# First expert tile built on TensorE from place matrices for its last four blocks, and first expert weights split during retention's last blocks

## The chip, the cores and the metric

The kernel runs on one core of one Trainium2 chip. The metric is the device time of one execution in microseconds; the kernel before was run three times, and the profile is of one more execution.

## What is computed

Three layers run one after the other on two sequences of 768 tokens with 512 features: a retention layer, a layer that routes each token to one of eight experts, and a mixture of four attention heads. The part around the change is the hand-over from the first to the second:

```python
def _moe_ref(x, w_gate, w_local, w1, w2):
    for b in range(B):
        prev_e = -1
        for s in range(S):
            fresh_e = int(np.argmax(logits[b, s]))
            if s == 0 or local_gate[b, s] < 0.5:
                e = fresh_e
            else:
                e = prev_e if prev_e >= 0 else fresh_e
            prev_e = e
            ...
            h = np.maximum(x[b, s] @ w1[e], 0.0)
            out[b, s] = p[e] * (h @ w2[e])
```

Here x is the output of the retention layer, `logits` are its products with the gate weights, and p is their softmax. An expert's first matrix is 512 x 1024, its second 1024 x 512.

## The kernel before

**Retention** works through NB = 12 blocks of 128 tokens, 0 to 11. For each block TensorE makes the scores, the outputs and the state; `rows_and_gates` (L1202) turns the output into token rows and multiplies it with the gate weights, `token_rows` (L573, ScalarE) copies the rows to `xrow`, and VectorE chooses experts in `fresh_choice` (L816). The blocks are routed in seven groups, `GROUPS`: five of two blocks and then blocks 10 and 11 alone. For a group, TensorE turns the choices (`turn_fresh`, L1210), ScalarE copies one half (`kept`, L581), VectorE counts the places by scans (`count_places`, L849), TensorE brings the places back to token order (`turn_places`, L1221), and VectorE reads them (`read_places`, L868) as whole numbers into `posi`. Group 5 is block 10 and group 6 is block 11.

**The hand-over.** GpSimd writes each block's rows with an indirect transfer (L471, the "scatter") into the DRAM tensor `tokens_by_expert`, where each expert has a region and each token its slot. When all twelve scatters have landed, the SP queue loads the first 256 slots of expert 0 into `xr` (L427), then writes zeros behind the rows of the first two experts (the "pads", L431), and then starts the loads of the second weight matrix (L416, named `raw<-in_w`, as those of the first at L412 are). All of these are issued by one queue, in this order. Ahead of them the same queue has issued the four loads of expert 0's first matrix and seven transfers of 480 KB that clear `outputs_by_expert` (L424).

**The experts** take tiles of TILE = 240 tokens. All products are made from high and low parts: ScalarE rounds a matrix from `raw` to `w1h` or `w2h` (`hi`, L617, the instruction at L620), VectorE subtracts it from `raw` to give `w1l` or `w2l` (`lo`, L936, L942), a quarter q at a time, and the tile is turned on TensorE (`turn_tile`, L1270, L1275) and split likewise (`tile_hi`, L624 and L627; `tile_lo`, L944 and L948). Stage one of a tile is 96 matmuls (L1298 to L1300) into banks 0 to 3, then comes the turn of the next tile, then stage two (L1313 to L1315). Before its first matmul stage two waits for `w2l` and for the first part of `hl` (L1001). VectorE makes `hl` behind all four quarters of `w2l`, and ScalarE makes `hh` (L664) behind all four quarters of `w2h`.

**Order.** Each engine's program is written out by hand; an engine works its own list in order and waits on semaphores. Between the last routing steps TensorE has idle products, `keep_clock` (L1249, L1252): two, two, and then BUSY = 16 behind the counts.

## Time and profile before

| | us |
|---|---|
| median of three runs | 427.59 |
| lowest, highest | 426.57, 428.21 |
| the profiled execution | 429.89 |
| its span, from the first instruction to the last | 428.3 |
| TensorE busy, share of the span | 405.4, 95% |
| VectorE, ScalarE, GpSimd busy | 250.4, 229.8, 77.6 |

The sum of a change is made against the span, and the difference is then put on the median. A row of a timeline has the start in us, the duration, the engine (PE is TensorE, DVE VectorE, ACT ScalarE, POOL GpSimd, SPq the queue of SyncE), the line, the operation, what it writes and reads, and a count where like instructions follow each other. In brackets stands the idle time before it and what ended it. The granted clock of TensorE was 1.00 in the whole span, which is its level of 2.4 GHz.

### The profile page before, as it was taken

The page shows a single profiled execution, that of the slowest core. Times are in us where ns is not written, and L with a number is a line of the kernel's source. Part 1 is how long each engine was busy: PE and PEld are TensorE (multiplying, and loading weights), DVE is VectorE, ACT ScalarE, POOL GpSimd, SP SyncE. Part 2 cuts the span into 40 slices and gives each one's busy share as a digit, 9 for nine tenths or more (in the row PEclk, how much of TensorE's full clock was granted, in tenths as well). Part 3 has the DMA queues.
Part 4 walks back from the last instruction along what each step waited for, and adds up shares of the span by engine and source line. Part 5 has one row for each costly group of instructions (what it writes and reads, how often), then busy time and mean ns, then how long its engine had stood idle before and what let it go on. Part 6 is the DMA issues. An engine that isn't in the chain of part 4 may idle for free.

```text
span 428.3 us, 9665 instructions
## 1 busy us (share of the span) xinstructions
PE 405.4 (95%) x3284; PEld 359.2 (84%) x3285; DVE 250.4 (58%) x488; ACT 229.8 (54%) x505; POOL 77.6 (18%) x99
## 2 busy tenths in 40 slices
PE   6998996999999999999999999899999899999986
PEld 5887874898989898999999897699778789988775
DVE  1576778876665657474646454446877332686740
ACT  4866664255646455464646363244766452476643
POOL 1012112011010101010000002610597200044330
PEclk9999999999999999999999999999999999999999
DMA  7968698699676767686757922624100030220003
GB/s 261 369 200 284 217 394 294 236 322 360 247 271 219 275 237 263 218 281 250 242 214 262 351 93 60 207 75 110 39 0 2 3 139 9 77 70 0 0 0 147
DMA packets 32522, 78.15 MB, mean 182 GB/s; under 512 B 3881, under 2 KB 4009, under 8 KB 32497
## 3 DMA queue, kind: packets, MB, share of 16 engines
q1 hardware_dynamic: 25953, 59.40, 40.3%
q0 software_dynamic: 4080, 14.16, 9.9%
q10 hardware_dynamic: 2464, 4.27, 2.7%
q8 instruction: 14, 0.23, 0.2%
q14 instruction: 11, 0.09, 0.1%
HBM read 56.29 MB, written 18.38 MB: 174 GB/s over the span
## 4 chain that ended last, share of the span: by engine, by line
PE 82%; DVE 6%; issue 3%; ACT 3%; DMA 3%; another core or an unknown queue 1%; SPq 1%; POOL 1%; ACTq 0%; DVEq 0%; POOLq 0%
PE bank L1298 7%; PE bank L1300 7%; PE bank L1299 7%; PE bank L1314 6%; PE bank L1315 6%; PE bank L1313 6%; PE bank L1423 5%; PE bank L1406 5%; PE bank L1388 3%; PE bank L1361 3%; PE bank L1360 3%; PE bank L1362 3%; PE bank L1392 2%; PE bank L1275 2%; PE bank L1252 2%
## 5 line engine op out<-in xcount | busy, mean ns | idle before, releaser
L1298 PE MATMUL bank<-xh,w1h 128*128 128x240 f32 x256 | 70.2, 274 | 0.6 <-DVE xl L948 0.6
L1300 PE MATMUL bank<-xh,w1l 128*128 128x240 f32 x256 | 70.1, 274 | 0.0
L1299 PE MATMUL bank<-xl,w1h 128*128 128x240 f32 x256 | 70.1, 274 | 0.0
L942 DVE TENSOR_TENSOR w2l<-raw,w2h 128x1024 fp32r<-128x1024 f32 x32 | 37.1, 1220 | 42.4 <-ACT w2h L620 42.4
L620 ACT ACTIVATE w2h<-raw 128x1024 fp32r<-128x1024 f32 x32 | 31.6, 1050 | 49.3 <-PE bank L1315 44.4
L1313 PE MATMUL bank<-w2h,hh 128*128 128x512 f32 x128 | 50.5, 395 | 0.0
L1315 PE MATMUL bank<-w2h,hl 128*128 128x512 f32 x128 | 49.9, 390 | 0.0
L1314 PE MATMUL bank<-w2l,hh 128*128 128x512 f32 x128 | 49.9, 390 | 0.0
L535 POOL TENSOR_SCALAR att<-att,stat,mixw 128x128 f32<-128x128 f32 (+5 forms) x48 | 33.9, 715 | 87.6 <-DVE stat L1109 87.6
L1298 PEld LDWEIGHTS bank<-xh,w1h 128*128 128x128 f32 x256 | 48.6, 190 | 1.3 <-DVE xl L948 1.0
L1299 PEld LDWEIGHTS bank<-xl,w1h 128*128 128x128 f32 x256 | 48.6, 190 | 0.3
L1300 PEld LDWEIGHTS bank<-xh,w1l 128*128 128x128 f32 x256 | 48.6, 190 | 0.0
L942 DVE TENSOR_TENSOR w1l<-raw,w1h 128x1024 fp32r<-128x1024 f32 x32 | 37.1, 1218 | 0.5
L1101 DVE TENSOR_REDUCE stat<-bank 128x1 f32<-128x128 f32 (+5 forms) x48 | 29.3, 622 | 11.0 <-PE bank L1392 10.3
L726 ACT ACTIVATE att<-bank,stat 128x128 f32<-128x128 f32 (+5 forms) x48 | 30.4, 634 | 10.0 <-DVE stat L1101 9.7
L1001 DVE SCALAR_TENSOR_TENSOR hl<-bank,hh 128x480 fp32r<-128x480 f32 x32 | 20.1, 655 | 25.5 <-ACT hh L664 25.5
L620 ACT ACTIVATE w1h<-raw 128x1024 fp32r<-128x1024 f32 x32 | 31.6, 1066 | 0.8 <-DMA raw<-in_w 0.8
L1406 PE MATMUL bank<-cst,att 128*128 128x128 f32 x168 | 26.9, 277 | 5.3 <-ACT attT L738 3.5
L479 POOL DMA_DIRECT2D xr<-tokens_by_expert x8 | 5.8, 722 | 143.6 <-PE bank L1275 133.3
L664 ACT ACTIVATE hh<-bank 128x480 fp32r<-128x480 f32 x32 | 17.3, 570 | 24.1 <-PE bank L1300 19.4
L1315 PEld LDWEIGHTS bank<-w2h,hl 128*128 128x128 f32 x128 | 24.0, 188 | 5.0
L1314 PEld LDWEIGHTS bank<-w2l,hh 128*128 128x128 f32 x128 | 24.1, 188 | 4.8
(172 smaller groups left out, 872.7 us busy)
## 6 DMA issues: line engine op xcount, KB each, us to landing
raw<-in_w SPq DMA_DIRECT2D x64, 512.0 KB, 5.5
xr<-tokens_by_expert POOLq DMA_DIRECT2D x8, 512.0 KB, 4.1
tokens_by_expert<-zero POOLq DMA_DIRECT2D x7, 512.0 KB, 5.6
outputs_by_expert<-zero SPq DMA_DIRECT2D x7, 480.0 KB
kt_in<-in_kT SPq DMA_DIRECT2D x12, 256.0 KB, 4.4
q_in<-in_qT SPq DMA_DIRECT2D x12, 256.0 KB, 3.1
out<-osb SPq DMA_DIRECT2D x12, 256.0 KB, 2.0
v_in<-in_vR SPq DMA_DIRECT2D x11, 256.0 KB, 3.8
```

What stands on the lines that cost most here:

```text
L535: pool.tensor_scalar(att_rows(n), att_rows(n), stat[:, qb, 6 + par:7 + par], mixw[:, qb, e:e + 1], ALU.mult, ALU.mult).then_inc(att_ready, 1)
L620: act.activation(dst, raw[:, q, :], ACT.Copy).then_inc(w_hi, 1)
L726: act.activation(att_rows(n), scores_psum(n, (qb + 1) * P), ACT.Exp, bias=stat[:, qb, par:par + 1], accum_out=stat[:, qb, 2 + par:3 + par] ...
L942: dve.tensor_tensor(part(low), raw[:, q, :], part(high).bitcast(F32), ALU.subtract).then_inc(w_lo, 1)
L1101: dve.reduce_max(stat[:, qb, par:par + 1], psum, AX.X, negate=True).then_inc(rowmax_ready, 1)
L1298: pe.matmul(to, w1h[:, dc, at], xh[:, dc, 0:TILE], start=(dc == 0), stop=False)
L1299: pe.matmul(to, w1h[:, dc, at], xl[:, dc, 0:TILE], start=False, stop=False)
L1300: last = pe.matmul(to, w1l[:, dc, at], xh[:, dc, 0:TILE], start=False, stop=(dc == DC - 1))
L1313: pe.matmul(to, hh[:, fb, at], w2h[:, fb, :], start=(fb == 0), stop=False)
L1314: pe.matmul(to, hh[:, fb, at], w2l[:, fb, :], start=False, stop=False)
L1315: last = pe.matmul(to, hl[:, fb, at], w2h[:, fb, :], start=False, stop=(fb == FB - 1))
L1406: last = pe.transpose(bank[:, to, i * P:(i + 1) * P], att_rows(n)[:, kb * P:(kb + 1) * P], ident)
```

## The change

Three things are changed.

1. **The first tile.** The SP queue loads `xr` as soon as the scatters of blocks 0 to 7 have landed. TensorE turns these rows straight into banks 0 and 1, and the rows of blocks 8 to 11 are added there by products: for each block and each quarter of the features, 128 rows of `xrow` against a 128 x 240 matrix `hot`, which is 1 where the token's place is that slot. GpSimd makes `hot` of blocks 8 and 9, VectorE those of 10 and 11, by comparing a row of slot numbers (`slots`, a new load of 120 KB ahead of the clearing transfers) with the places. The 20 idle products between the routing steps and behind the counts are gone; the turn and the sixteen products stand in their place.
2. **The first weights.** ScalarE rounds quarters 0 and 1 in the turn of block 10 and quarters 2 and 3 behind the loop, between its last routing steps. The low parts are made by GpSimd and no longer by VectorE.
3. **The scatters of blocks 8 to 11** stand on GpSimd behind that work and behind a wait for the first tile's load. The SP queue waits for them between the load of `xr` and the pads.

Core of the diff:

```diff
-BUSY = 16
...
+HOT = 4
...
+    small[:, C_SLOT:C_SLOT + TILE] = np.arange(TILE)[None, :] + 1
...
+            sp.dma_start(slots[:, :], small[:, C_SLOT:C_N]).then_inc(slots_in, 16)
...
-            for s in range(XRING):
-                sp.wait_ge(scattered[s], 16 * NB // XRING)
+            for j in range(NB - HOT):
+                sp.wait_ge(scattered[j], 16)
...
             sp.dma_start(xr[:, :, :], rows(xs, 0, TW).rearrange("(a p) n -> p a n", p=P)).then_inc(first_tile_in, 16)
+            for j in range(NB - HOT, NB):
+                sp.wait_ge(scattered[j], 16)
             sp.wait_ge(pads_ready, 1)
...
+            def first_w1_low(q):
+                pool.wait_ge(w_hi, q + 1)
+                pool.tensor_tensor(w1l[:, q, :], raw[:, q, :], w1h[:, q, :].bitcast(F32), ALU.subtract).then_inc(w_lo, 1)
+
             for g, (a, z) in enumerate(GROUPS):
+                if a == NB - HOT:
+                    for q in range(3):
+                        first_w1_low(q)
+                    pool.wait_ge(slots_in, 16)
+                    pool.wait_ge(places_read, g + 1)
+                    for j in range(a, z):
+                        pool.tensor_scalar(hot[:, j - a, :], slots[:, :], places[:, j, 0:1], None,
+                                           ALU.is_equal).then_inc(hot_early, 1)
+                    first_w1_low(3)
+                    pool.wait_ge(first_tile_in, 16)
                 pool.wait_ge(pos_ready, g + 1)
...
-            pool.wait_ge(first_tile_in, 16)
+            for j in range(NB):
+                pool.wait_ge(scattered[j], 16)
...
+                if i == NB - 2:
+                    hi(0, 0, w1h, 0)
+                    hi(0, 1, w1h, 0)
                 if i % C < C - 1:
                     decay_state(i)
+            hi(0, 2, w1h, 0)
             kept(len(GROUPS) - 2)
+            hi(0, 3, w1h, 0)
...
-            for q in range(4):
-                hi(0, q, w1h, 0)
...
+            def hot_rows(j, place):
+                dve.tensor_scalar(hot[:, j - (NB - HOT), :], slots[:, :], place, None, ALU.is_equal).then_inc(hot_late, 1)
+
             def read_places(g):
                 a, z = GROUPS[g]
                 at = bank[:, 7, HP * HD:HP * HD + (z - a) * (E + 1)].rearrange("p (j n) -> p j n", n=E + 1)
                 dve.wait_ge(places_done, g + 1)
+                if z == NB:
+                    hot_rows(a, at[:, 0, 0:1])
...
+            dve.wait_ge(slots_in, 16)
+            dve.wait_ge(places_read, last)
+            hot_rows(NB - 2, places[:, NB - 2, 0:1])
             read_places(last)
...
-            for q in range(4):
-                lo(0, q, w1h, w1l, 0)
-            tile_lo(0)
+            tile_lo(0, 0)
+            dve.wait_ge(w_lo, 4)
...
+            def first_turned(dc):
+                return bank[:, dc // 2, dc % 2 * TW:(dc % 2 + 1) * TW]
+
+            def turn_first_rows():
+                pe.wait_ge(first_tile_in, 16)
+                for dc in range(DC):
+                    for th in range(TH):
+                        pe.matmul(first_turned(dc)[:, th * P:(th + 1) * P], xr[:, th, dc * P:(dc + 1) * P], ident,
+                                  start=(dc % 2 == 0 and th == 0), stop=False, is_transpose=True, skip_group_check=True)
+
+            def add_hot(j, dcs):
+                k = j - (NB - HOT)
+                pe.wait_ge(xrow_ready, j + 1)
+                if k < 2:
+                    pe.wait_ge(hot_early, k + 1)
+                else:
+                    pe.wait_ge(hot_late, k - 1)
+                for dc in dcs:
+                    last = pe.matmul(first_turned(dc)[:, 0:TILE], xrow[:, j, dc * P:(dc + 1) * P], hot[:, k, :],
+                                     start=False, stop=(j == NB - 1), skip_group_check=True)
+                    if j == NB - 1 and dc % 2:
+                        last.then_inc(tileT_done, 1)
+
             turn_fresh(last_g - 1)
             turn_places(last_g - 2)
             rows_and_gates(NB - 1)
-            keep_clock(2)
+            turn_first_rows()
+            add_hot(NB - 4, (0, 1))
             turn_fresh(last_g)
             turn_places(last_g - 1)
-            keep_clock(2)
+            add_hot(NB - 4, (2, 3))
+            add_hot(NB - 3, (0, 1))
             turn_places(last_g)
...
-            keep_clock(BUSY)
-            pe.wait_ge(first_tile_in, 16)
-            turn_tile()
+            add_hot(NB - 3, (2, 3))
+            add_hot(NB - 2, range(DC))
+            add_hot(NB - 1, range(DC))
             pe.wait_ge(route_ready, 1)
             pe.wait_ge(delta_ready, 1)
```

TensorE at the end of retention. The names are what is written and read: `fr` choices, `post` places to be turned, `cst` constants. Before:

```order
L1206 MATMUL bank<-row_gate,xT 128x137 x3
L1252 MATMUL bank<-cst 128x256 x2
L1218 MATMUL bank<-cst,fr 8x128 [waits sel_ready,keepT_ready,fresh_ready]
L1218 MATMUL bank<-cst,fr 8x128
L1228 MATMUL bank<-cst,post 128x9 [waits places_read,state_ready,pos_ready,post_ready]
L1252 MATMUL bank<-cst 128x256 x2
L1228 MATMUL bank<-cst,post 128x9 [waits places_read,state_ready,pos_ready,post_ready]
L1266 MATMUL bank<-cst,seq_count 1x8 [waits cnt_ready,seq_counted]
L1267 MATMUL bank<-cst,cnt 1x8
L1252 MATMUL bank<-cst 128x256 x16
L1275 MATMUL bank<-cst,xr 128x128 [waits first_tile_in]
```

The same place now:

```order
L1239 MATMUL bank<-row_gate,xT 128x137 x3
L1295 MATMUL bank<-cst,xr 128x128 [waits first_tile_in]
L1295 MATMUL bank<-cst,xr 128x128 x7
L1306 MATMUL bank<-hot,xrow 128x240 [waits hot_early,xrow_ready]
L1306 MATMUL bank<-hot,xrow 128x240
L1251 MATMUL bank<-cst,fr 8x128 [waits sel_ready,keepT_ready,fresh_ready]
L1251 MATMUL bank<-cst,fr 8x128
L1261 MATMUL bank<-cst,post 128x9 [waits places_read,state_ready,pos_ready,post_ready]
L1306 MATMUL bank<-hot,xrow 128x240 [waits hot_early,xrow_ready]
L1306 MATMUL bank<-hot,xrow 128x240
L1306 MATMUL bank<-hot,xrow 128x240 [waits hot_early,xrow_ready]
L1306 MATMUL bank<-hot,xrow 128x240
```

The wait for `first_tile_in`, which stood behind all routing steps, now stands ahead of the turn of block 11's choices.

GpSimd behind the scatter of block 7, now:

```order
L477 TENSOR_TENSOR w1l<-raw,w1h 128x1024 [waits w_hi] x3
L486 TENSOR_SCALAR hot<-slots,places 128x240 [waits places_read,slots_in]
L486 TENSOR_SCALAR hot<-slots,places 128x240
L477 TENSOR_TENSOR w1l<-raw,w1h 128x1024 [waits w_hi]
L493 DMA tokens_by_expert<-xrow,posi 14336x512 [waits xrow_ready,pos_ready,first_tile_in]
L493 DMA tokens_by_expert<-xrow,posi 14336x512 [waits xrow_ready]
L493 DMA tokens_by_expert<-xrow,posi 14336x512 [waits xrow_ready,pos_ready] x2
```

Before, the four scatters followed the eight others with nothing between. The last four have moved behind six computing instructions and the tile's load.

## Rows read from the trace of the kernel before

**Rows 1.** Chain that ended last, hand-over: start us, us, what
```profile
75.04 7.10 PE bank L1252 x32
84.98 0.37 PE bank L1298
96.00 0.87 PE bank L1275 x8
96.87 0.24 PE bank L1313
```

**Rows 2.** Timeline, TensorE, 66 to 86 us
```profile
69.38 1.21 PE L1206 MATMUL bank<-row_gate,xT 128*128 128x137 f32 x8
...
72.20 0.38 PE L1218 MATMUL bank<-cst,fr 128*8 128x128 f32 x2 [0.76 <-DVE fr L841]
...
74.48 0.39 PE L1228 MATMUL bank<-cst,post 8*128 8x9 f32 x2 [0.52 <-DVE post L865]
...
81.98 1.04 PE L1275 MATMUL bank<-cst,xr 128*128 128x128 f32 x8
```

**Rows 3.** Timeline, queue of SyncE, 51 to 84 us
```profile
51.75 2.10 SPq L412 DMA_DIRECT2D raw<-in_w  x4
53.89 3.54 SPq L424 DMA_DIRECT2D outputs_by_expert<-zero  x7
78.34 0.42 SPq L427 DMA_DIRECT2D xr<-tokens_by_expert  x1
80.27 1.54 SPq L431 DMA_DIRECT2D tokens_by_expert<-zero  x2
```

**Rows 4.** Timeline, GpSimd, 61 to 77 us
```profile
61.22 0.96 POOL L471 DMA_INDIRECT tokens_by_expert<-xrow,posi  x1 [8.70 <-DVE posi L872]
62.49 0.96 POOL L471 DMA_INDIRECT tokens_by_expert<-xrow,posi  x1 [0.30 <-issue]
...
75.34 0.95 POOL L471 DMA_INDIRECT tokens_by_expert<-xrow,posi  x1 [1.01 <-DVE posi L872]
```

**Rows 5.** Landing of the scatter issued at 61.2
```profile
DMA to landing us min/median/max: 8.9/8.9/8.9
```

**Rows 6.** Landing of the last scatter (2.9) and of the load L427 (3.5)
```profile
DMA to landing us min/median/max: 2.9/3.2/3.5
```

**Rows 7.** Landing of the tile load that GpSimd issues at 86.6
```profile
xr<-tokens_by_expert POOLq DMA_DIRECT2D x1, 512.0 KB, 7.0
```

**Rows 8.** Landing of the four loads L412 issued at 51.7 to 53.4
```profile
DMA to landing us min/median/max: 5.4/6.5/7.2
```

**Rows 9.** Busy by 2 us stretches: five engines, PEclk, DMA share, GB/s
```profile
72.00:74.00 2.00, 1.76 (x8) 1.06 (x8) 1.18 (x5) 1.38 (x3) 0.70 (x2) 1.00 0.73 266
74.00:76.00 2.00, 1.52 (x11) 1.35 (x12) 1.35 (x10) 2.00 (x3) 0.99 (x2) 1.00 0.38 145
```

**Rows 10.** Timeline, ScalarE, 64 to 77 us
```profile
64.49 1.06 ACT L569 ACTIVATE state<-state_sum,lead 128x64 f32<-128x64 f32 x4 [2.47 <-DVE state_sum L807]
...
68.00 0.27 ACT L586 ACTIVATE keepT<-bank 8x128 f32<-8x128 f32 x1 [1.69 <-PE bank L1218]
...
72.80 3.88 ACT L620 ACTIVATE w1h<-raw 128x1024 fp32r<-128x1024 f32 x4
```

**Rows 11.** Timeline, ScalarE, the last quarter of w2h
```profile
93.39 1.06 ACT L620 ACTIVATE w2h<-raw 128x1024 fp32r<-128x1024 f32 x1 [1.60 <-DMA raw<-in_w]
```

**Rows 12.** Timeline, VectorE, 74 to 98 us
```profile
74.90 0.16 DVE L872 TENSOR_SCALAR posi<-bank 128x1 int32<-128x1 f32 x1 [0.48 <-PE bank L1228]
...
95.63 2.35 DVE L1001 SCALAR_TENSOR_TENSOR hl<-bank,hh 128x480 fp32r<-128x480 f32 x4
```

**Rows 13.** Groups by line and shape, GpSimd: busy us, mean ns, idle
```profile
L541 POOL TENSOR_SCALAR x<-x,p_all 128x512 f32<-128x512 f32 x6 | 9.4, 1562 | 0.0
...
L535 POOL TENSOR_SCALAR att<-att,stat,mixw 128x768 f32<-128x768 f32 x8 | 7.8, 982 | 5.4 <-DVE stat L1109 5.4
...
L535 POOL TENSOR_SCALAR att<-att,stat,mixw 128x256 f32<-128x256 f32 x8 | 4.4, 554 | 5.7 <-DVE stat L1109 5.7
```

More of the change, by code:

```diff
@@ L63 @@
 C_ID2 = C_HALVES + TH * MAXH
-C_N = C_ID2 + P + HD
+C_SLOT = C_ID2 + P + HD
+C_N = C_SLOT + TILE
 L_CAUSAL, L_KD, L_CG = 0, P, P + H
@@ L131, in sem @@
             return ctx.enter_context(nc.semaphore(name))
-        cst = sb("cst", [P, C_N])
+        cst = sb("cst", [P, C_SLOT])
         ident = cst[:, C_ID:C_ID + P]
@@ L183, in build_kernel @@
         zero = sb("zero", [P, 2 * D])
+        slots = sb("slots", [P, TILE])
+        hot = sb("hot", [P, HOT, TILE])
         table_warm = sb("table_warm", [E, 1])
@@ L400, in _ @@
             sp.dma_start(ydec[:, :], decay[:, L_N:]).then_inc(ydec_in, 16)
-            sp.dma_start(cst[:, :], small).then_inc(small_in, 16)
+            sp.dma_start(cst[:, :], small[:, 0:C_SLOT]).then_inc(small_in, 16)
             by_pair = wgate.rearrange("(m a p) e -> p a m e", p=P, a=2)
@@ L603, in _, with hi @@
             decay_state(0)
+            def hi(e, q, into, second):
+                act.wait_ge(raw_in[q], 32 * e + 16 * second + 16)
+                dst = into[:, 2 * q:2 * q + 2, :].rearrange("p a n -> p (a n)") if second else into[:, q, :]
+                act.activation(dst, raw[:, q, :], ACT.Copy).then_inc(w_hi, 1)
             for i in range(1, NB):
@@ L609, in _, with tile_hi @@
                     decay_values(i + 1)
+                if i == NB - 2:
+                    hi(0, 0, w1h, 0)
+                    hi(0, 1, w1h, 0)
                 if i % C < C - 1:
                     decay_state(i)
+            hi(0, 2, w1h, 0)
             kept(len(GROUPS) - 2)
+            hi(0, 3, w1h, 0)
             token_rows(NB - 1)
             kept(len(GROUPS) - 1)
-            def hi(e, q, into, second):
-                act.wait_ge(raw_in[q], 32 * e + 16 * second + 16)
-                dst = into[:, 2 * q:2 * q + 2, :].rearrange("p a n -> p (a n)") if second else into[:, q, :]
-                act.activation(dst, raw[:, q, :], ACT.Copy).then_inc(w_hi, 1)
-            for q in range(4):
-                hi(0, q, w1h, 0)
-            def tile_hi(g):
+            def tile_hi(g, turned=4):
                 for j in range(2):
                     act.wait_ge(tileT_done, 2 * g + j + 1)
-                    act.activation(xh[:, 2 * j:2 * j + 2, :].rearrange("p a n -> p (a n)"), bank[:, 4 + j, :],
+                    act.activation(xh[:, 2 * j:2 * j + 2, :].rearrange("p a n -> p (a n)"), bank[:, turned + j, :],
                                    ACT.Copy).then_inc(xh_ready, 1)
@@ L642, in tile_out @@
                     act.dma_start(rows(ys, row, live), ysb[0:live, th, :]).then_inc(ey_stored[th], 16)
+            tile_hi(0, 0)
             act.wait_ge(route_ready, 1)
-            tile_hi(0)
             act.wait_ge(prob_step, 1)
@@ L942, in lo, with tile_lo @@
                 dve.tensor_tensor(part(low), raw[:, q, :], part(high).bitcast(F32), ALU.subtract).then_inc(w_lo, 1)
-            def tile_lo(g):
+            def tile_lo(g, turned=4):
                 for j in range(2):
@@ L947, in tile_lo @@
                     dve.wait_ge(xh_ready, 2 * g + j + 1)
-                    dve.tensor_tensor(part(xl), bank[:, 4 + j, :], part(xh).bitcast(F32), ALU.subtract).then_inc(xl_ready, 1)
+                    dve.tensor_tensor(part(xl), bank[:, turned + j, :], part(xh).bitcast(F32), ALU.subtract).then_inc(xl_ready, 1)
             dve.tensor_copy(seq_row[:, 0:1], bank[0:1, 6, 2 * E - 1:2 * E]).then_inc(seq_step, 1)
-            for q in range(4):
-                lo(0, q, w1h, w1l, 0)
-            tile_lo(0)
+            tile_lo(0, 0)
+            dve.wait_ge(w_lo, 4)
             def prob_link(ins, n):
@@ L1251, in keep_clock @@
                 for _ in range(n):
-                    pe.matmul(bank[:, 0, 0:2 * P], ident, cst[:, 0:2 * P], start=True, stop=True)
+                    pe.matmul(bank[:, 2, 0:2 * P], ident, cst[:, 0:2 * P], start=True, stop=True)
             last_g = len(GROUPS) - 1
+            def first_turned(dc):
[18 more added lines that the diff above has]
+                        last.then_inc(tileT_done, 1)
             turn_fresh(last_g - 1)
```

1 line of the change is left out of this document (added).

## Prediction, made before the changed kernel was run

> **What bounds the kernel now.** I read the chain that ended last first, over the hand-over. It runs on TensorE's idle products until 82.1, then through the turn and split of the first tile, and stage one of the experts begins at 84.98, ends at 96.00, and stage two begins at 96.87 behind the next tile's turn [rows 1]. The idle products are only a cover. TensorE's timeline shows what is under them: the turn starts at 81.98 [rows 2], when the load of `xr` issued at 78.34 [rows 3] is back (3.5 us, [rows 6]). So the first matmul of the experts hangs on the last scatter (issued 75.34, [rows 4], landed 2.9 us later, [rows 6]) and on the load behind it.
>
> A second chain starts at the same scatter. The SP queue issues the pads at 80.27, and only behind them the loads of the second matrix [rows 3]. ScalarE rounds the last quarter from 93.39 to 94.45 [rows 11], VectorE subtracts, and its first `hl` begins at 95.63 and takes a quarter of 2.35, so that it ends at about 96.3 [rows 12]. Stage two begins at 96.87 [rows 1]. The slack of this second chain is 0.58 us. What the change gains in front of stage one counts only as far as this chain moves too; and what this chain loses beyond 0.58 us is lost.
>
> **When is the early load back?** It waits for the scatters of blocks 6 and 7, issued at 61.22 and 62.49 [rows 4]. At that time the queue is full: the loads of the first matrix from 51.75, and from 53.89 the seven clearing transfers [rows 3]. The scatter of block 6 needed 8.9 us to land [rows 5], until 70.1. For block 7 the trace gives no landing; with the same 8.9 us it lands at 71.4. The load is issued at 71.5 at the earliest. It stands in the SP queue behind the clearing transfers and the new 120 KB, and the DMA engines are 0.73 busy from 72 to 74 and 0.38 from 74 to 76 [rows 9], from which I read that the clearing ends near 74. Bounds for this load are 3.5 us (quiet, [rows 6]) and 7.0 us (full, [rows 7]): back at 75.0 or at 78.5. I take 75.3, near the quiet end, because the busy share is falling.
>
> **The wait on TensorE.** The wait for this load stands ahead of the turn of block 11's choices. TensorE is done with the rows of block 11 at 70.6 (69.38 + 1.21, [rows 2]) and idle until 75.3. Then come the turn, 0.87 [rows 1], and two products of block 8. Sixteen idle products of 256 columns took 7.10 us [rows 1], 0.444 each; one of 240 columns costs 0.42, two 0.84. Block 11's choices are turned at 77.0 and no longer at 72.20 [rows 2]: +4.8. Before, their places were read at 74.90 [rows 12], 2.7 us later. Now four products (1.68) stand in between; they end at 79.5, while the places would be ready to turn at 79.3 (74.48 + 4.8, [rows 2]): +0.2. VectorE makes the row matrix of block 11 ahead of `posi`. No row shows this; a quarter of 2.35 us for 480 columns [rows 12] gives some 0.3 for 240, the small operation there 0.16, and I take 0.35. Block 10's matrix fits in the 0.48 that VectorE is idle there [rows 12]. The places are read at 74.90 + 4.8 + 0.2 + 0.35 = 80.25.
>
> **The second chain then.** GpSimd issues a scatter 0.44 after the places (75.34 less 74.90), so at 80.7, and it lands at 83.6. From the issue of L427, which ended at 78.76, to the first pad were 1.5 us [rows 3]; this stays, as the queue must still read the pad's address. The first pad goes out at 85.1 and not at 80.27: +4.85. The pads and the four loads behind them are the same transfers, so the last quarter is rounded 4.85 later. Stage two is held until 0.58 less: +4.3.
>
> **Stage one.** Behind the places (79.9) and the counts (0.4) ten products remain, 4.2 us: the tile is complete at 84.5, against 83.0 before (81.98 + 1.04, [rows 2]): +1.5. Stage one starts at 86.5, ends at 97.5, the next turn at 98.4; stage two could start there and waits until 101.2. So this part lies inside the other.
>
> **Moves that I cost at nothing.** ScalarE's first two roundings (0.97 each, 3.88 / 4) fill the 2.47 idle ahead of the state of block 10, and the third the 1.69 ahead of `keepT` [rows 10]; the loads issued until 53.85 need at most 7.2 us [rows 8], so they are there by 61.1. Without this cover they would cost up to 2 us in retention; but TensorE's wait until 75.3 would hide that too. VectorE no longer makes the low parts; it then waits for the tile, so nothing is gained at the end. GpSimd: four subtractions of 1024 columns. Nearest rows are one input with 512 columns, 1.56, and 768 columns, 0.98 [rows 13]; the bounds are 1.2 and 3.1 us each. With 3.1 three are done at 72.8, two row matrices of 0.55 (256 columns, [rows 13]) at 73.9, the fourth at 77.0. Three scatters at 1.27 each before the last one at 80.7 ask for a start by 76.9. So up to the upper bound it costs nothing.
>
> The Trainium skill (GPSIMD Engine Reference, section 3.1) gives 4497 ns for such a subtraction's kin, a two-input addition of 2048 columns; half of it, an estimate from that page, is 2.25 us, and by it GpSimd would be ready at 73.6 and the sum the same. No row here shows a two-input operation on GpSimd.
>
> **Sum:** +4.3 us at stage two, all of it late behind one load. After it TensorE is busy without a gap, and the next first matrix is not needed before the second stage is through, so nothing is given back. The span goes from 428.3 to 432.6, the profiled execution from 429.89 to 434.2, the median from 427.59 to 431.9.
>
> **Rivals.**
> (a) *The early load is early enough.* If the scatters of blocks 6 and 7 land in 2.9 to 5 us and not 8.9, or the load passes the clearing, it is back by 70.6 and TensorE doesn't wait. Block 11's choices are turned at 72.3, the pads go out at about 80.3, and stage two gains some 0.5: 427.1. Each us by which the load is back before 75.3 takes 1 us off; it decides at 71.0, where the sum is zero, and at 73.1 it is 0.5%. For it: a quiet landing takes 2.9. Against it: 8.9 was measured for just this transfer. To be faster by over 0.5% it needs more: the pads and second-matrix loads, 13.1 us from 80.27 to 93.39, would have to shrink by 2 us and more, up to the 3.2 us by which stage one would then begin earlier: 424.4.
> (b) *TensorE's clock falls.* Before, the granted clock was 1.00 (2.4 GHz) in every stretch, with idle products in the waits. Now there are 4.7 us idle at 70.6 and some 3 us at 98.4. If the clock goes to 1.2 GHz, the turn, the two and the four products ahead of the last places (0.87 + 0.84 + 1.68) take twice as long: +3.4, 435.3; in both waits about 437.5. Against it: the rows show no fall to measure. The Trainium skill (TensorE: Matmul & The Clock Gate, section "HAM oscillation") says that long idle gaps bring the half clock; by it this rival would be the forecast, 435.3, and as no row here bears it out I leave it at a quarter.
> (c) *GpSimd is slower than its rows*, say 3.6 us a subtraction where it shares with VectorE: four times 0.5 more, +2, 434.
>
> **Chances.** Forecast 0.43, its own range 430.0 to 433.5 (load back between 73.5 and 77); (b) 0.25; (c) 0.07; (a) 0.25, of which 0.08 with the second-matrix loads shorter too. A measurement of this kernel can tell about 0.5%, 2.1 us, from no change: faster 0.08, same 0.17, slower 0.75. The range runs from (a)'s 427.1 to 437.5, both waits at the low clock; beyond it lie the 0.08 below and about as much above, where the load needs 7.0 us and the clock falls too.
>
> **What would show it.** In the changed kernel: TensorE idle from about 70.6 to 75.3 ahead of the turn of `xr`; the last scatter at 80.7 and not 75.34; the pads near 85; first expert matmul near 86.5; a gap ahead of stage two, ended by VectorE's `hl`. Wrong, if TensorE doesn't wait ahead of the turn, if the second-matrix loads are issued before 82, or if the granted clock is below 1.00.

## The result, and the profile after it

| | before | changed |
|---|---|---|
| median of the runs, us | 427.9 (4 runs, 426.57 to 429.70) | 437.04 (4 runs, 435.68 to 438.06) |
| ratio, 95% interval | | 1.0219 (1.0178 to 1.0261) |
| the profiled execution, its span, us | 429.89, 428.3 | 435.68, 434.1 |
| granted clock, mean of the span | 1.00 | 0.988 |

The change makes the kernel 9.1 us slower, where 4.3 us were forecast. Ratios leave out executions over 1.5% above the fastest of the same kernel, which only the first of the three combinations below had. The profiled execution is the fastest of the four, with a granted clock of 0.988 where the other three have 0.980 and take 436.76 to 438.06 us. The loss lies in the hand-over. Timeline of TensorE in the changed kernel, where [rows 2] stand before (L1251 turns choices, L1261 places, L1239 are the rows of block 11, L1295 is the turn of `xr`, L1306 the products with the place matrices, L1371 stage two):

```profile
69.81 0.58 PE L1251 MATMUL bank<-cst,fr 128*8 128x128 f32 x2 [5.55 <-DVE sel L881]
71.00 1.02 PE L1261 MATMUL bank<-cst,post 8*128 8x9 f32 x4 [0.61 <-DVE post L891]
...
74.33 1.51 PE L1295 MATMUL bank<-cst,xr 128*128 128x128 f32 x8 [0.19 <-DMA xr<-tokens_by_expert]
...
77.89 0.38 PE L1251 MATMUL bank<-cst,fr 128*8 128x128 f32 x2 [1.23 <-DVE fr L867]
...
102.68 0.79 PE L1371 MATMUL bank<-w2h,hh 128*128 128x512 f32 x1 [3.02 <-DVE hl L1034]
```

The wait of the forecast is nearly absent: 0.19 us ahead of the turn of `xr`. In its place TensorE waits 5.55 us, two steps earlier, for VectorE's `sel`. What VectorE did then, and what GpSimd did (the low parts L477, then the last scatter L493), is in their timelines:

```profile
62.22 5.88 DVE L851 SCALAR_TENSOR_TENSOR fresh<-logits,cst 128x1 f32<-128x1 f32 x1
...
74.41 2.27 DVE L851 SCALAR_TENSOR_TENSOR fresh<-logits,cst 128x1 f32<-128x1 f32 x1
...
101.98 2.34 DVE L1034 SCALAR_TENSOR_TENSOR hl<-bank,hh 128x480 fp32r<-128x480 f32 x4
```

```profile
61.12 6.97 POOL L477 TENSOR_TENSOR w1l<-raw,w1h 128x1024 fp32r<-128x1024 f32 x3
...
74.31 2.35 POOL L477 TENSOR_TENSOR w1l<-raw,w1h 128x1024 fp32r<-128x1024 f32 x1
...
81.44 0.96 POOL L493 DMA_INDIRECT tokens_by_expert<-xrow,posi  x1 [0.94 <-DVE posi L903]
```

A step of one number per partition takes 5.88 us. It ends at 68.10; GpSimd's third subtraction ends at 68.09 (61.12 + 6.97). The next such step takes 2.27 and ends at 76.68; the fourth subtraction ends at 76.66. The reading is that VectorE was held until GpSimd was through; the experiments test it. The second hold reaches TensorE too: it waits 1.23 us for the choices of block 11 (77.89), behind the turn of `xr` and two products. The queue of SyncE (the tile's load, the pads, the second matrix), which answers to [rows 3]:

```profile
70.44 0.42 SPq L433 DMA_DIRECT2D xr<-tokens_by_expert  x1
85.76 1.53 SPq L439 DMA_DIRECT2D tokens_by_expert<-zero  x2
87.65 2.39 SPq L421 DMA_DIRECT2D raw<-in_w  x4
```

And the clock, which was 1.00 in all of before (stretches of 2 us with the busy time and count of PE, PE's loads, VectorE, ScalarE and GpSimd, then the granted clock, the DMA share and GB/s, as in [rows 9]):

```profile
68.00:70.00 2.00, 0.18 (x2) 0.12 (x2) 1.86 (x8) 0.00 (x0) 0.08 (x1) 0.60 0.93 330
...
72.00:74.00 2.00, 2.00 (x9) 1.82 (x8) 1.46 (x5) 0.00 (x0) 1.51 (x2) 0.50 0.66 252
74.00:76.00 2.00, 1.81 (x11) 1.66 (x11) 1.78 (x2) 0.60 (x1) 2.00 (x2) 0.69 0.01 4
...
102.00:104.00 2.00, 1.32 (x3) 1.12 (x4) 2.00 (x5) 2.00 (x5) 0.56 (x1) 0.63 0.91 307
104.00:106.00 2.00, 2.00 (x6) 1.52 (x6) 2.00 (x4) 2.00 (x3) 0.00 (x0) 0.51 0.75 190
```

The clock falls to 0.50, that is 1.2 GHz, within the 5.55 us without work, and again at the end of the 3.02 us ahead of stage two. For these two waits the trace agrees with the Trainium skill (TensorE: Matmul & The Clock Gate, "HAM oscillation"), by which idle gaps of TensorE bring the half clock; its rule stood in the prediction as a rival. Two runs below don't follow the length of the wait: one falls behind waits of 0.62 and 0.81 us, one doesn't behind 3.16.

### The profile page after: what moved, and what is told of

The parts are those of the page before. It is cut to its first block, busy times and chain, and to the rows that moved or that the text cites. A ratio compares the mean times of both kernels' runs of the same rounds, so it can differ in the third digit from the quotient of the medians.

```text
span 434.1 us, 9668 instructions
## 1 busy us (share of the span) xinstructions
PE 407.8 (94%) x3276; PEld 360.9 (83%) x3277; DVE 254.9 (59%) x486; ACT 229.7 (53%) x505; POOL 89.2 (21%) x105
## 4 chain that ended last, share of the span: by engine, by line
PE 79%; DVE 7%; DMA 4%; issue 4%; ACT 2%; POOL 2%; SPq 1%; DVEq 0%; ACTq 0%; POOLq 0%
PE bank L1371 7%; PE bank L1373 6%; PE bank L1372 6%; PE bank L1358 6%; PE bank L1357 6%; PE bank L1356 6%; PE bank L1481 5%; PE bank L1464 5%; PE bank L1446 3%; PE bank L1418 3%; PE bank L1419 3%; PE bank L1420 3%; PE bank L1450 2%; DMA raw<-in_w 2%; PE bank L1192 2%
## 5 line engine op out<-in xcount | busy, mean ns | idle before, releaser
L1371 PE MATMUL bank<-w2h,hh 128*128 128x512 f32 x128 | 51.4, 402 | 3.0 <-DVE hl L1034 3.0
L1134 DVE TENSOR_REDUCE stat<-bank 128x1 f32<-128x128 f32 (+5 forms) x48 | 29.3, 621 | 10.8 <-PE bank L1450 10.0
L976 DVE TENSOR_TENSOR w1l<-raw,w1h 128x1024 fp32r<-128x1024 f32 x28 | 32.5, 1220 | 1.1 <-ACT w1h L630 0.7
L1371 PEld LDWEIGHTS bank<-w2h,hh 128*128 128x128 f32 x128 | 24.4, 191 | 8.1 <-DVE hl L1034 3.3
```

The source lines that it names most:

```text
L976: dve.tensor_tensor(part(low), raw[:, q, :], part(high).bitcast(F32), ALU.subtract).then_inc(w_lo, 1)
L1134: dve.reduce_max(stat[:, qb, par:par + 1], psum, AX.X, negate=True).then_inc(rowmax_ready, 1)
L1371: pe.matmul(to, hh[:, fb, at], w2h[:, fb, :], start=(fb == 0), stop=False)
```

## Experiments

Each has its own question; the table gathers the main ones. "Last scatter", "pads" and "stage two" are the starts in the profile.

| run | median, us | ratio (interval) | last scatter | pads | stage two |
|---|---|---|---|---|---|
| before, profiled again | 426.51 | 0.999 | 72.12 | 78.55 | 95.31 |
| changed | 437.04 | 1.022 (1.018 to 1.026) | 81.44 | 85.76 | 102.68 |
| lows on VectorE | 436.73 | 1.018 (1.011 to 1.025) | 83.32 | 87.63 | 105.98 |
| weights part alone | 436.71 | 1.019 (1.012 to 1.025) | 82.36 | 87.10 | 106.19 |
| clearing behind the load | 436.50 | 1.021 (1.017 to 1.026) | 81.83 | 86.11 | 103.20 |
| clearing in retention | 436.50 | 1.022 (1.019 to 1.025) | 81.06 | 85.38 | 102.42 |
| clearing in retention, lows on VectorE | 426.37 | 0.999 (0.997 to 1.001) | 73.18 | 77.69 | 94.36 |

### The kernel before once more

Nothing is changed; the question is what of the first profile belongs to one execution.

> The kernel before once more, unchanged, for a second profile. In the profiled execution of before two steps of VectorE were released late, by something the trace doesn't name (3.5 us in all), while all profiled executions of kernels with the change reach block 11 about 2.4 us earlier. If these waits vary from execution to execution, this profile has fewer of them and a span near 425 to 427; if they belong to the kernel before, the span is again 428 and block 11's first product begins again at 61.8.

Its median is 426.51 us; the profiled execution took 426.86, with a span of 425.3, as expected if the waits vary. Timelines of TensorE, GpSimd and SyncE's queue:

```profile
68.98 0.38 PE L1218 MATMUL bank<-cst,fr 128*8 128x128 f32 x2 [0.76 <-DVE fr L841]
...
95.31 0.50 PE L1313 MATMUL bank<-w2h,hh 128*128 128x512 f32 x1
```

```profile
72.12 0.96 POOL L471 DMA_INDIRECT tokens_by_expert<-xrow,posi  x1 [1.01 <-DVE posi L872]
```

```profile
53.28 3.88 SPq L424 DMA_DIRECT2D outputs_by_expert<-zero  x7
76.63 0.42 SPq L427 DMA_DIRECT2D xr<-tokens_by_expert  x1
78.55 1.53 SPq L431 DMA_DIRECT2D tokens_by_expert<-zero  x2
```

The choices of block 11 are turned at 68.98 and not at 72.20 [rows 2], the last scatter goes out at 72.12 and not at 75.34 [rows 4]. In the profile of the prediction VectorE had waited in retention where it doesn't here:

```profile
64.03 0.43 DVE L807 TENSOR_TENSOR state_sum<-bank,state 128x256 f32<-128x256 f32 x1 [1.88 <-remote]
```

That execution was 3 us behind at this place. The clearing transfers were not: they go out at 53.28 here, 53.89 there, 53.26 in the changed kernel. So routing and these transfers don't shift together. Here stage two begins at 95.31, 0.12 us behind the turn of the second tile (94.16 + 1.03), because its first `hl` is only then ready: this execution has none of the 0.58 us of slack that the prediction read in the first.

### The low parts on VectorE

Everything of the change stays, but VectorE makes the low parts of the first matrix behind routing, as before.

```diff
-                    for q in range(3):
-                        first_w1_low(q)
...
-            tile_lo(0, 0)
-            dve.wait_ge(w_lo, 4)
+            for q in range(4):
+                lo(0, q, w1h, w1l, 0)
+            tile_lo(0, 0)
```

> The changed kernel, with the four low parts of expert 0's first matrix made by VectorE behind the routing as before; the early rounding on ScalarE, the early tile load and the place products stay. Theory P (GpSimd's two-input subtractions hold VectorE's choice step for blocks 10 and 11, recorded as 5.88 us and 2.27 us where 0.16 is usual): both steps are back at 0.16 us, TensorE doesn't stand still for 5.5 us ahead of the turn of block 10's choices, and the time is the one forecast for a late tile load alone, +4 to +5 over before, 432 to 433. Theory L (the late load and the order of transfers explain all 9 us): the time stays at 436 to 438.

```profile
62.60 0.16 DVE L844 SCALAR_TENSOR_TENSOR fresh<-logits,cst 128x1 f32<-128x1 f32 x1
```

```profile
75.81 1.97 PE L1289 MATMUL bank<-cst,xr 128*128 128x128 f32 x8 [8.35 <-DMA xr<-tokens_by_expert]
...
91.38 0.57 PE L1350 MATMUL bank<-xh,w1h 128*128 128x240 f32 x1 [3.00 <-DVE xl L975]
```

```profile
92.00:94.00 2.00, 2.00 (x11) 2.00 (x11) 1.73 (x8) 0.00 (x0) 0.79 (x1) 0.50 1.01 341
```

VectorE's step is back at 0.16 us (its timeline, then TensorE's), so the subtractions were what held it. But the time stays at 436.73: now TensorE waits 8.35 us for the tile's load, which is issued at 70.53. That wait is the forecast's, and longer than the 4.7 us forecast, because routing is not 3 us late here. So the expectation was right on the step and wrong on the time (432 to 433). Stage one begins at 91.38, held by VectorE, which makes the low parts only from 85.5 on. The last fence is a stretch of stage one at half clock, which lasts until 97.6: the stage takes 13.8 us (91.38 to 105.19) where the second profile of before has 10.9.

### The weights part alone

In the kernel before, with ScalarE's early rounding (not shown in the cut) and GpSimd's subtractions ahead of the scatters; the tile is loaded and turned as before.

```diff
...
+                if a == 8:
+                    for q in range(3):
+                        first_w1_low(q)
+                if a == 10:
+                    first_w1_low(3)
```

> The kernel before with the weights part alone: ScalarE rounds the first matrix in retention's last blocks, GpSimd subtracts quarters 0 to 2 behind the scatter of block 7 and quarter 3 behind that of block 9; the first tile is loaded as before. Theory P: VectorE's choice step of block 10 lasts about 5 us, the last scatter and with it the whole hand-over is 4 to 6 us later: 431.5 to 433.5. Theory L: VectorE is only relieved, no loss: 427 to 428.

```profile
62.34 5.88 DVE L837 SCALAR_TENSOR_TENSOR fresh<-logits,cst 128x1 f32<-128x1 f32 x1
```

```profile
85.18 0.42 SPq L427 DMA_DIRECT2D xr<-tokens_by_expert  x1
```

```profile
91.59 1.04 PE L1286 MATMUL bank<-cst,xr 128*128 128x128 f32 x8
```

VectorE's timeline shows the same hold of 5.88 us, though no early load and no place matrices are there. The last scatter goes out at 82.36, the half clock lasts from 66.8 to 87.3, and the time is 436.71, above the 431.5 to 433.5 expected. This part alone gives a loss as large as the whole. Not all of it is the hold itself: the tile's load (SyncE's queue) is back 3.5 us after its issue, at 88.7, but TensorE turns the tile only at 91.59. The idle products behind the counts stand ahead of the turn, and at half clock they take 9.76 us and not 7.17. So here the clock costs some 2.6 us by way of products that were meant to keep it up.

### One input instead of two on GpSimd

```diff
-                pool.tensor_tensor(w1l[:, q, :], raw[:, q, :], w1h[:, q, :].bitcast(F32), ALU.subtract).then_inc(w_lo, 1)
+                pool.tensor_scalar(w1l[:, q, :], raw[:, q, :], 0.0, None, ALU.mult).then_inc(w_lo, 1)
```

> The changed kernel, with GpSimd's four subtractions replaced by products of one input with 0 of the same shape; it leaves out the low part of expert 0's first matrix. Theory P, if the hold goes with GpSimd's time on the shared reads: the operation takes 1.0 to 1.6 us and not 2.3, the choice step of block 10 is held for 1.5 to 3 us and not 5.9: time 2 to 3.5 us under the changed kernel, 433.5 to 435. If only a two-input operation of GpSimd holds VectorE, the step is back at 0.16 and the time at 432 to 433. Theory L: no change, 437.

```profile
60.94 8.27 POOL L477 TENSOR_SCALAR w1l<-raw 128x1024 fp32r<-128x1024 f32 x3
```

```profile
62.03 0.16 DVE L851 SCALAR_TENSOR_TENSOR fresh<-logits,cst 128x1 f32<-128x1 f32 x1
...
62.56 1.23 DVE L862 TENSOR_SCALAR fr<-fresh 128x8 f32<-128x8 f32 x1
```

On GpSimd (first fence) one input takes 2.76 us each (8.27 / 3), longer than two inputs with 2.32 (6.97 / 3). VectorE (second fence) is no longer held for long: delays of about 1 us, spread over several steps. TensorE begins the rows of block 11 at 68.77, where it is 71.95 in the changed kernel and 66.26 with the low parts on VectorE: over half of the delay is gone, not all. TensorE then waits 3.28 us for the load at 74.24 and the time is 437.59, as only the expectation's "no change" had it. So what matters is the kind of GpSimd's work more than its length; and again the load takes the place of the hold.

### The choice step with one input

```diff
+                if n == 1:
+                    dve.tensor_scalar(fresh[:, a:z], logits[:, a:z, E], FRESH_BELOW, 0.0,
+                                      ALU.is_le, ALU.max).then_inc(fresh_step, 1)
...
```

> The changed kernel, with VectorE's first choice step of blocks 10 and 11 written with one SBUF tensor input and not two. Theory P: this step falls to 0.16 us, and the wait of some 5 us moves to the next VectorE step with two inputs in SBUF (the product of the maximum test and the ranks, or the count's scan), so the time stays at 436 to 438. If instead something about that one instruction was slow, the time falls by 5 us to 432.

```profile
62.67 5.62 DVE L860 SCALAR_TENSOR_TENSOR ranked<-logits,top,cst 128x8 f32<-128x8 f32 x1
```

The step itself falls to 0.15 us, and VectorE's next step that reads two tensors of SBUF is held for 5.62 us instead. 437.07 us. The Trainium skill (SBUF — State Buffer, "Who interferes with whom") says that an instruction of VectorE with two inputs in SBUF contends with one of GpSimd that reads SBUF, and that one with a single input doesn't outside the 2-port modes, which it says a `tensor_scalar` can enter. This run agrees for both kinds (0.15 us with one input, 5.62 with two). In the run above it is less clear. The 1.23 us there are a `tensor_scalar` step, which the exception could cover. But a two-input step took 0.16 us beside GpSimd, where the rule would have it wait.

### The clearing transfers behind the tile's load

```diff
-            for g in range(MAX_TILES - CLEARED, MAX_TILES):
-                sp.dma_start(rows(ys, g * TILE, TILE)...
...
             sp.dma_start(xr[:, :, :], rows(xs, 0, TW)...
+            for g in range(MAX_TILES - CLEARED, MAX_TILES):
+                sp.dma_start(rows(ys, g * TILE, TILE)...
```

> The changed kernel, with the seven clearing transfers of outputs_by_expert issued behind the first tile's load and not ahead of it. The scatters of blocks 6 and 7 should land in 3 to 5 us and not in 9 to 10, and the load be back near 68 and not at 74.3. If the late load still decides, 4 to 5 us are gained: 432. If VectorE, held by GpSimd, decides by now (TensorE waited for the load for only 0.19 us in the profile of the changed kernel), 0 to 1.5 us are gained: 435.5 to 437.

```profile
62.60 5.89 DVE L850 SCALAR_TENSOR_TENSOR fresh<-logits,cst 128x1 f32<-128x1 f32 x1
```

The load goes out at 63.22 (70.44 with the change as it is), and TensorE doesn't wait for it. VectorE's step is still held for 5.89 us, the last scatter is at 81.83, the time 436.50. The late load is not needed for the loss.

### The clearing transfers in retention, with and without the hold

To take the load's wait away with no clearing behind it either, the seven transfers are issued one per block in blocks 3 to 9:

```diff
             for i in range(2, NB):
                 load_turned(i)
                 load_plain(i)
+                if i == 3:
+                    sp.wait_ge(zeroed, 1)
+                if 3 <= i < 3 + CLEARED:
+                    g = MAX_TILES - CLEARED + i - 3
+                    sp.dma_start(rows(ys, g * TILE, TILE)...
```

> The changed kernel with only the clearing transfers moved, one per block in blocks 3 to 9; GpSimd still makes the low parts in routing. Nothing of the computation is left out. Theory (the held VectorE steps suffice alone for the whole loss): VectorE's choice step of block 10 is still held until GpSimd's third subtraction ends (about 5.9 us from 62), TensorE waits 5 us for the choices, the last scatter goes out near 81.5, the pads near 86, and the time is 435 to 437.5. Rival (the late tile load was the cause): the last scatter near 77, the pads near 81.5, and the time is 430 to 432.

> The changed kernel with the clearing transfers issued one per block in retention (blocks 3 to 9) and the low parts of the first matrix on VectorE behind routing; the pads stay ahead of the second matrix's loads. Nothing of the computation is left out. Theory (forecast's mechanism with its causes away): the early tile load is issued near 60, the tile is turned by 67.5, the last scatter goes out near 72.8, and as no 512 KB of second weights lie ahead of them the pads go out near 77.5; the loads of the second matrix end near 88.5, the second tile's load on GpSimd goes out near 84 and is not waited for; stage one begins at 80.9, stage two near 92.5, against 85.0 and 96.9 in the kernel before. That gives 423 to 425 us, ratio 0.990 to 0.996. Rival (the clock falls wherever the place products are the only cover, and the clock decides): a stretch at half clock of 5 us or more between 80 and 105, and the kernel stays at 427 to 431 us.

With GpSimd's subtractions left in, the time is 436.50; TensorE's timeline:

```profile
69.42 0.59 PE L1253 MATMUL bank<-cst,fr 128*8 128x128 f32 x2 [5.55 <-DVE sel L883]
...
102.42 0.79 PE L1373 MATMUL bank<-w2h,hh 128*128 128x512 f32 x1 [3.25 <-DVE hl L1036]
```

With the low parts on VectorE too, it is 426.37, 10 us less, and the same as before (ratio 0.9989, 0.9972 to 1.0006). TensorE's timeline and two stretches:

```profile
67.58 1.03 PE L1291 MATMUL bank<-cst,xr 128*128 128x128 f32 x8
...
81.24 0.57 PE L1352 MATMUL bank<-xh,w1h 128*128 128x240 f32 x1 [3.18 <-DVE xl L977]
...
94.36 0.48 PE L1367 MATMUL bank<-w2h,hh 128*128 128x512 f32 x1
```

```profile
80.00:82.00 2.00, 0.76 (x3) 0.76 (x4) 1.73 (x5) 0.28 (x1) 0.00 (x0) 0.74 0.94 299
82.00:84.00 2.00, 2.00 (x12) 2.00 (x11) 1.73 (x9) 0.00 (x0) 0.79 (x1) 0.50 0.99 320
```

The tile is turned at 67.58 without a wait, the pads go out at 77.69. Stage two begins 0.95 us earlier than in the second profile of before (95.31), where 92.5 was expected, 2.8 us earlier. The rest stands in the rows: stage one waits 3.18 us for VectorE, whose four low parts now come last (4.61 us), and TensorE runs at half clock until 84.4. Stage one takes 12.3 us (81.24 to 93.57); in the second profile of before it takes 10.9 (83.31 to 94.16). These 1.5 us are the clock's. So the expectation's 423 to 425 was not reached, though its mechanism was. The rival's stretch of 5 us isn't in this profile, which has 3.4 us at half (granted clock 0.996). But five of the twelve executions have 0.991, by an estimate some 7.7 us at half (0.009 of 425.4, twice), and take 426.64 to 427.47 us, while six of the seven others take 425.64 to 426.10. So the clock takes back about 1 us in these.

The same move in the kernel before:

> The kernel before with the clearing transfers spread over retention's blocks 3 to 9, nothing else changed. The hand-over of before hangs on the last scatter, which lands in 2.9 us anyway, so nothing is gained there: 426 to 428; a loss of over 1 us would show that retention's loads suffer from the clearing.

425.9 us, ratio 0.9967 (0.9948 to 0.9987). This is the fastest of all versions, by little. The tile's load is issued at 75.14 and not at 76.63, and stage one begins at 81.72 and not at 83.31. But stage two waits 1.74 us for `hl` and begins at 95.36, as in the second profile of before: the second chain alone bounds it there. Where the gain lies isn't settled. Against this version, which has the same move, the one with both causes away is some 0.9 us slower (0.9989 against 0.9967).

### The second matrix ahead of the last scatters

```diff
+            for q in range(4):
+                sp.wait_ge(w_lo, q + 1)
+                load_w2(0, q)
             for j in range(NB - HOT, NB):
                 sp.wait_ge(scattered[j], 16)
```

> The changed kernel, with the four loads of expert 0's second matrix issued ahead of the wait for the last scatters and of the pads. Theory of the second chain (stage two is held by the second weights): stage two starts right behind the turn of the second tile, near 98.5 and not at 102.7, and at full clock: 4 to 6 us gained, 431 to 433. Rival (the late first stage decides): less than 2 us gained, 435 to 437.

```profile
70.53 6.87 SPq L421 DMA_DIRECT2D raw<-in_w  x4
86.73 1.51 SPq L442 DMA_DIRECT2D tokens_by_expert<-zero  x2
```

```profile
87.95 0.38 PE L1356 MATMUL bank<-xh,w1h 128*128 128x240 f32 x1
...
99.61 0.48 PE L1371 MATMUL bank<-w2h,hh 128*128 128x512 f32 x1
```

431.09 us, ratio 1.0078 (1.0045 to 1.0111): 6 us less than with the change as it is. In SyncE's queue the loads go out from 70.53 and no longer from 87.65. The rest of the change, hold and load included, is the same. Stage one isn't earlier (87.95 against 86.55), the pads are even later (86.73), and stage two doesn't wait. So some 6 of the 9 us reach the end through the second matrix and the half clock behind its wait. The rest is late already at stage one: against the second profile of before it begins 4.6 us later (87.95 less 83.31), stage two 4.3 (99.61 less 95.31), and the span is 4.4 us longer (429.7 less 425.3); the ratio gives 3.3 us.

### Idle products in the first wait

Eleven idle products stand ahead of the turn of block 10's choices.

> The changed kernel, with eleven idle products of 256 columns ahead of the turn of block 10's choices, where TensorE stood still for 5.5 us and came back at the half clock. Theory of the clock: the granted clock stays at 1.00 there, the rows of block 11 take 1.2 us and not 2.2, the turn of the tile 0.9 and not 1.5, and the time falls by 1 to 2.5 us, 434.5 to 436. Rival (only waits count): the clock stays and the time doesn't change.

```profile
69.54 0.38 PE L1251 MATMUL bank<-cst,fr 128*8 128x128 f32 x2 [0.62 <-DVE sel L881]
70.73 0.61 PE L1261 MATMUL bank<-cst,post 8*128 8x9 f32 x4 [0.81 <-DVE post L891]
71.33 2.19 PE L1239 MATMUL bank<-row_gate,xT 128*128 128x137 f32 x8
76.18 1.97 PE L1295 MATMUL bank<-cst,xr 128*128 128x128 f32 x8 [2.65 <-DMA xr<-tokens_by_expert]
```

434.6 us, with a wide interval (1.0082 to 1.0234). The time is as expected, the reason isn't: the products fill the wait for `sel` (5.02 us of work up to 68.9), but the clock falls all the same at 71.2, and the rows of block 11 take 2.19 us and not 1.21. Only two short waits lie ahead of the fall, 0.62 and 0.81 us; the wait of 2.65 us for the load comes after it, and the half clock lasts until 81.5. What brought this fall is open. The four executions order by their clock: 431.28 us at 0.996, 434.17 at 0.991, 435.02 and 437.20 at 0.988. How much the clock costs by itself isn't settled by so few.

### Three combinations

All three have the low parts on VectorE. The first has the clearing behind the load; the second the same with the second matrix first; the third the clearing in retention with the second matrix first.

> The changed kernel with both causes taken away: the clearing behind the tile's load, and the low parts of the first matrix made by VectorE behind the routing. Expected if these two are the causes: neither VectorE nor TensorE waits for more than 1.5 us at the end of retention, the last scatter and the pads go out as early as before, the first expert matmul comes as early as before or up to 1 us earlier: 426 to 428.5. Rival (the order of the scatters, the pads and the second weights alone costs): 431 to 433.

> The changed kernel with three edits: clearing behind the tile's load, low parts of the first matrix on VectorE, and the second matrix's loads ahead of the wait for the last scatters and of the pads. If the three causes are all, stage two is no longer held by the second weights, stage one starts near 81 and stage two near 93 to 95, the time is level with before, 425.5 to 428.5. If the load of the second tile, which still stands behind the pads, is late instead, stage two starts 1 to 3 us later: 428.5 to 430.

> As the kernel with three edits, but the seven clearing transfers are issued one for each of retention's blocks 3 to 9 and so neither ahead of the first tile's load nor behind it. If the full transfer queue at the end of retention is the cause of the late landings, the last scatter lands in 3 us, the pads go out near 78, and the time is 424 to 427. If retention's own loads are delayed by the clearing, block 11 starts later by 1 to 4 us and the time is 427 to 431.

They gave 432.36, 434.0 and 433.18 us (ratios 1.0092, 1.0153, 1.0139). The first figure is of six executions; all ten spread from 427.78 to 436.29, the widest of any version. Both first causes are gone in all of them: in the first the last scatter goes out at 72.97 and stage one starts at 81.02. But each move puts a transfer in front of another that is soon needed. Chosen rows of SyncE's queue (its first row shows six of the seven transfers) and of TensorE in the first:

```profile
63.70 7.02 SPq L432 DMA_DIRECT2D outputs_by_expert<-zero  x6
...
83.73 1.55 SPq L438 DMA_DIRECT2D tokens_by_expert<-zero  x2
```

```profile
81.02 0.38 PE L1349 MATMUL bank<-xh,w1h 128*128 128x240 f32 x1 [3.16 <-DVE xl L974]
...
96.16 1.86 PE L1326 MATMUL bank<-cst,xr 128*128 128x128 f32 x8 [4.12 <-DMA xr<-tokens_by_expert]
```

The clearing, issued late, is still under way when the last scatter is issued; the pads go out 10.8 us behind it and not 4.3 (85.76 less 81.44 in the changed kernel). In the two others the second matrix stands ahead of the pads (86.12 and 81.21). In all three the second tile's load, which waits for the pads, is late, and TensorE waits for it (4.12 here, 3.36 and 5.39 in the others) and then runs at half clock. Ahead of stage one the first waits 3.16 us and the clock stays at 1.00; with 3.01 us in the second it falls. The expectations missed the late second tile or, in the second, took it for 1 to 3 us and 428.5 to 430.

## Why the prediction was wrong in size

**Direction held, and so did the path behind the last scatter.** Loads and pads came where they were put: the tile's load issued at 70.44 (71.5 forecast) and back at 74.3 by the wait of TensorE (75.3), last scatter 81.44 (80.7), first pad 85.76 (85.1), stage one 86.55 (86.5), a gap ahead of stage two ended by `hl`. VectorE's row matrix took 0.33 to 0.35, as forecast. Rival (a) is out: the load was back at 74.3 and not by 70.6. That the last scatter fits is in part luck. The forecast brought it there by 4.7 us of waiting for the load; in the trace that wait is 0.19 us, and the hold of VectorE brought it there.

**The sum, term by term.** Stage two was forecast at 101.2 and came at 102.68. Against the second profile of before, the loss is made of:

| | us |
|---|---|
| forecast | 4.3 |
| base: stage two at 95.31 in the second profile of before, 96.87 in the chain of the first (96.63 in its timeline, so 0.2 of this is the view) | 1.6 |
| stage two later than forecast: 102.68 less 101.2 | 1.5 |
| half clock behind it, work from 102.68 to 105.95: 3.3 at half | 1.6 |
| sum | 9.0 |
| spans: 434.1 less 425.3 | 8.8 |

The table is of the profiled executions. The medians differ by 9.1 us too, but the other three executions of the changed kernel, with 0.980, were by an estimate some 7 us longer at half clock (0.008 of 435, twice), so in them the clock's part is likely larger than 1.6.

**First step that failed: the wait for the load, 4.7 us, was sized from one execution, and the difference was put on the median.** The prediction took +4.3 from one execution, 429.89, and added it to 427.59. That is right only if all of its terms shift with the execution. The load's return doesn't: it hangs on the clearing transfers (with these behind it, the load goes out at 63.22 and not at 70.44), issued at about 53 in each kernel, while routing in that execution was 3 us late (72.20 against 68.98). So the wait was taken too short. By the same steps and the second profile, the rows of block 11 are done at 67.4, and the wait until 75.3 is 7.9 us and not 4.7; the run with the low parts on VectorE shows 8.35.

**Second step: "up to the upper bound it costs nothing" for GpSimd.** The duration was right: 2.32 us for each subtraction, inside the bounds of 1.2 and 3.1, and next to the 2.25 estimated from the Trainium skill (GPSIMD Engine Reference, section 3.1). What was missing is that VectorE stands still meanwhile: 5.88 and 2.27 us, of which the prediction had nothing. It looked only at who comes late on GpSimd's own engine. With the forecast's own cause taken away and this one left, nothing is gained (436.50 us), so the term put at nothing is enough for the whole loss. The Trainium skill's rule on two-input instructions (SBUF — State Buffer, "Who interferes with whom") spoke against this change and was not weighed.

**Why the two don't add.** Crossed, they give the clearest result of the study (the load was made early by moving the clearing behind it or into retention; the lower right is the second):

| | load late | load early |
|---|---|---|
| VectorE held | 437.04 | 436.50, 436.50 |
| VectorE free | 436.73 | 426.37 |

Either of them costs about all of the loss. With the clearing behind the load the lower right is 432.36, as the late second tile takes its place there. The hold delays block 10's choices by 5.55 us; the load delays the same chain one block later; the longer one hides the other. With VectorE free and the load late part of the loss has another form: the low parts follow routing, so stage one itself is late (91.38) and runs partly at half clock. The forecast named a true cause, and its wait fell to 0.19 us in the trace because the other stood in front of it.

**Third step: "the same transfers" behind the pads.** From the first pad to `hl` the changed kernel needs 16.2 us (85.76 to 101.98). The prediction carried over 15.4 (80.27 to 95.63, [rows 3] and [rows 12]); the second profile of before has 16.1 (78.55 to 94.60). This is 0.8 of the 1.5 us in the table, again taken from one execution; the other 0.7 is the pads' own lateness.

**Fourth step: the clock at "a quarter".** Rival (b) came true ahead of stage two, the second of the two waits it named. The other fall came in a wait that it didn't name, the one for `sel`. Behind that one, the rows of block 11 end at 74.14 and the load comes back at 74.33, so most of the fall may be hidden; no run shows it. Behind the wait ahead of stage two nothing hides it, 1.6 us by the rows. No run measured it apart.

**What stays open.** How much of the loss with the load late alone is the half clock (70.3 to 80.6 there, and 90.9 to 97.6), what brings its falls, and whether the version that takes both causes away would beat the kernel before if its clock didn't fall between 81.0 and 84.4; no run here keeps the clock there.

## What to carry to other kernels

Before an elementwise step is moved to GpSimd, look at which steps VectorE has in that stretch: what counts is less how long GpSimd takes than who stands still meanwhile. A wait between an engine's work and a transfer that hangs on another queue must be sized from more than one execution, since the two ends don't drift together. And where two changes of one edit each delay the same chain, take away one, the other and both: here one alone gave back next to nothing, and both gave back everything, but only where the transfers moved for it stood in front of no other: moved behind the tile's load, they left some 4 us of the loss.

## What the runs showed of the hardware

VectorE was held through three GpSimd instructions in a row (5.88 us, to the end of the third), not until the end of the first, which was already about half done. A GpSimd `tensor_scalar` with one input of 128 x 1024 took 2.76 us where a subtraction with two took 2.32. TensorE's clock fell to half at the end of a wait of 3.02 us ahead of stage two, and stayed at full speed in both profiles of the kernel before, whose waits were at most 1.25 us in the hand-over. The length of one wait didn't decide alone: in one run the clock fell behind waits of 0.62 and 0.81 us, in another it stayed at 1.00 behind one of 3.16.
